# Attention in a fused kernel: the order inside a tile is scores, product, transposes; a unit's product falls wholly in the next unit; four input buffers

**Profiler page.** One profiled execution on the slowest core, in us unless ns is written; L12 is line 12 of the kernel. 1 busy time (PEld: TensorE's weight loads), 2 busy tenths in 40 slices (PEclk: granted clock), 3 DMA queues, 4 the chain that ended last, 5 costly groups with the idle time before them and its releaser, 6 DMA issues. The chain is left out here.

```text
span 1103.5 us, 20536 instructions
## 1 busy us (share of the span) xinstructions
PE 1042.8 (94%) x8494; PEld 905.4 (82%) x8494; DVE 452.2 (41%) x1077; ACT 402.5 (36%) x900; POOL 122.2 (11%) x230
## 2 busy tenths in 40 slices
PE   5558999999979999999999989999999999999998
PEld 2126666666659999999999988989898999999897
DVE  7946777777756223323322255212131212122121
ACT  6746677667654212112221154212121212212121
POOL 0014545544520000000000000000000000000000
PEclk9968999999999999999999999999999999999999
DMA  6760624435530720111021031101101010101000
GB/s 222 249 200 6 241 92 153 128 106 169 176 88 12 282 66 10 56 65 44 20 81 44 22 118 58 58 6 53 50 9 58 0 57 0 57 0 57 0 20 19
DMA packets 49879, 86.96 MB, mean 79 GB/s; under 512 B 7568, under 2 KB 29200, under 8 KB 49808
## 3 DMA queue, kind: packets, MB, share of 16 engines
q1 hardware_dynamic: 49808, 85.96, 23.6%
HBM read 56.18 MB, written 29.77 MB: 78 GB/s over the span
## 5 line engine op out<-in xcount | busy, mean ns | idle before, releaser
L955 PE MATMUL f_up<-f_x_h,f_up_h 128*128 128x288 f32 x576 | 171.3, 297 | 5.1 <-DVE f_up_l L896 5.1
L955 PE MATMUL f_up<-f_x_h,f_up_l 128*128 128x288 f32 x576 | 170.6, 296 | 0.0
L955 PE MATMUL f_up<-f_x_l,f_up_h 128*128 128x288 f32 x576 | 170.0, 295 | 0.0
L1114 DVE TENSOR_TENSOR f_prod<-f_up,f_gate 128x256 f32<-128x256 f32 x108 | 45.8, 424 | 277.7 <-ACT f_gate L1084 277.6
L1148 PE MATMUL f_up<-carried_y_h,f_up_h 128*128 128x256 f32 x480 | 135.3, 282 | 3.8 <-DVE f_up_l L1106 3.8
L1148 PE MATMUL f_up<-carried_y_l,f_up_h 128*128 128x256 f32 x480 | 136.1, 283 | 0.0
L1148 PE MATMUL f_up<-carried_y_h,f_up_l 128*128 128x256 f32 x480 | 135.2, 282 | 0.0
L668 PE MATMUL at_score<-ai_qkv 64*128 64x288 f32 x640 | 105.6, 450 | 21.5 <-DVE at_low L539 15.0
L668 PEld LDWEIGHTS at_score<-ai_qkv 64*128 64x128 f32 x640 | 59.5, 196 | 68.1 <-DVE at_low L539 45.8
L955 PEld LDWEIGHTS f_up<-f_x_h,f_up_h 128*128 128x128 f32 x576 | 108.6, 188 | 5.6 <-DVE f_up_l L896 5.6
L539 DVE CUSTOM_DVE_ANT_0 at_prob<-at_score,ai_bias 128x576 f32<-128x576 f32 x128 | 91.9, 755 | 48.5 <-PE at_score L668 48.5
(11 more groups left out here) (96 smaller groups left out, 1966.9 us busy)
## 6 DMA issues: line engine op xcount, KB each, us to landing
ai_qkv<-in_qkv SPq DMA_DIRECT2D x16, 928.0 KB, 5.3
scratch_bias<-weights_raw SPq DMA_DIRECT2D x36, 295.5 KB, 3.3
ai_bias<-scratch_bias SPq DMA_DIRECT2D x16, 288.0 KB, 3.9
weights_raw<-in_moe_w SPq DMA_DIRECT2D x3, 1536.0 KB, 7.7
scratch_yh<-y_high SPq DMA_DIRECT2D x16, 288.0 KB, 2.2
scratch_yl<-y_low SPq DMA_DIRECT2D x16, 288.0 KB, 2.6
out<-f_o_sb SPq DMA_DIRECT2D x18, 256.0 KB, 2.0
ai_bias<-scratch_bias SPq DMA_DIRECT2D x16, 256.0 KB, 3.8
```

The lines of the kernel that those rows point to most:

```text
L955: i = nc.tensor.matmul(up_ps[f % 2][m][:, 0:N], w[:, m * KD + k, f * P:f * P + P], x[e][:, k], start=(k == 0 and j == 0), stop=(k == KD - ...
L1114: nc.vector.tensor_tensor(prod[f % 2][:], up_ps[f % 2][1][:, 0:N], gate[f % 2][:], ALU.mult).then_inc(prod_done, 1)
```

**Timings so far.**

| what | value |
|---|---|
| three runs | 1106.15, 1108.05, 1109.76 us; median 1108.05 |
| the profiled execution | 1105.29 us, span 1103.5 us |
| busy over the span | PE 94%, PEld 82%, DVE 41%, ACT 36%, POOL 11% |
| 0 to 40 us | DVE busy 33.18, ACT 28.64, PE 23.84; DMA share 0.74 |
| 40 to 68 us | DVE busy 20.04, ACT 18.41, PE 14.31; DMA share 0.80 |
| 68 to 100 us | PE busy 23.27 of 32; granted clock 0.64 |
| 100 to 315 us (attention in its steady state) | PE busy 206.33 of 215, DVE 161.56, ACT 151.65, POOL 111.32; granted clock 1.00 |

**Computes.**

```python
def _attn_ref(q, k, v, w1, b1, w2):          # q, k, v: (4, 8, 576, 64), float32
    scores = scale * np.matmul(q, k.transpose(0, 1, 3, 2))
    ...
    scores = scores + bias.transpose(2, 0, 1)[None, :, :, :]      # (8, 576, 576), from positions
    scores = scores - np.max(scores, axis=-1, keepdims=True)
    attn = np.exp(scores)
    attn = attn / (np.sum(attn, axis=-1, keepdims=True) + 1e-09)
    return np.matmul(attn, v)

x = attn_out.transpose(0, 2, 1, 3).reshape(2304, 512)
h = np.maximum(np.maximum(x @ w1, x @ w2), x @ w3); y = h @ w_out            # d_ff 768
out = (1 / (1 + np.exp(-(y @ w_gate))) * (y @ w_val)) @ w_out2               # d_ff 1536
```

**Change tried.** The number of input buffers goes from three to four, and the load of a later unit is asked for accordingly. In a tile the piece of the product comes before the transposes, not behind them. The pieces are those of the unit before, in the order half 0 (two steps, three steps), half 1 (two, two, one). ScalarE empties the first half at tile 2 and the second at tile 0 of the unit after. The last unit's product follows the loop as a whole.

```diff
--- before.py
+++ after.py
@@ -316,7 +316,7 @@
-    LOADS = 3
+    LOADS = 4
     def __init__(self, nc, ctx, B, H, S, D, qkv, ident_dram, bias_dram, weights_dram, carried):
         space = Space(nc, ctx, "ai_")
@@ -402,7 +402,7 @@
     STEPS = FULL + 1
     WEIGHTS_AT = (0, 1, UNITS - B, UNITS - B + 1)
-    PRODUCT = {4: (0, 0, 0, 2), 0: (1, 0, 2, 5), 1: (1, 1, 0, 2), 2: (1, 1, 2, 4), 3: (1, 1, 4, 5)}
+    PRODUCT = {0: (0, 0, 2), 1: (0, 2, 5), 2: (1, 0, 2), 3: (1, 2, 4), 4: (1, 4, 5)}
     with ExitStack() as ctx:
         space = Space(nc, ctx, "at_")
         sb, ps, sem = space.sb, space.ps, space.sem
@@ -487,10 +487,10 @@
                         sp.wait_ge(biased, count_biased(u, i, 1))
                         given.load_bias(sp, u // B + 1, i)
-                if u and u + 2 < UNITS:
+                if u and u + given.LOADS - 1 < UNITS:
                     sp.wait_ge(summed, 2 * u)
-                    given.load(sp, u + 2)
+                    given.load(sp, u + given.LOADS - 1)
                 if u:
                     store(u - 1)
                 if u == UNITS - 2:
@@ -612,13 +612,14 @@
             exps(0, 1)
             for u in range(UNITS):
                 for i in range(TILES):
-                    if u and i == 1:
+                    if u and i == 2:
                         take_out(u - 1, 0)
-                    if u and i == 4:
-                        take_out(u - 1, 1)
+                    if u > 1 and i == 0:
+                        take_out(u - 2, 1)
                     if later(u, i, 2):
                         exps(*later(u, i, 2))
                     take_lower(u, i)
+            take_out(LAST - 1, 1)
             take_out(LAST, 0)
             take_out(LAST, 1)
@@ -694,13 +695,11 @@
                 for i in range(TILES):
                     if later(u, i, LEAD):
                         scores(*later(u, i, LEAD))
+                    if u:
+                        product(u - 1, *PRODUCT[i])
                     turn_tile(u, i)
-                    back, half, k0, k1 = PRODUCT[i]
-                    if u - back >= 0:
-                        product(u - back, half, k0, k1)
-            for i in range(TILES - 1):
-                _, half, k0, k1 = PRODUCT[i]
-                product(LAST, half, k0, k1)
+            for i in range(TILES):
+                product(LAST, *PRODUCT[i])
```

**Effect.** About level: a run takes 0.46% more time than it did.

The kernel after took 1112.65 us (median of 5 runs, 1110.99 to 1113.75), the kernel before 1107.42 us beside it (5 runs). The ratio is 1.0046, 95% interval 1.0027 to 1.0065: about 5 us slower.

What follows compares the result with a forecast made beforehand. Two nearly equal loops bound a tile: TensorE's work and the scores-VectorE ring. 0.45 us a unit, 7 us over 15 units, plus 1 us each for last product and fourth load: 1117, overlap-adjusted to 1115 us, range 1107 to 1122.

Steps and rivals of the forecast that it cites:

- the ring: Steady attention: scores fill two PSUM tensors, VectorE reads both, next scores may start; about 2.9 us, bounding a tile beside TensorE's work.
- The pairing of pieces and tiles: Steady attention: tile 0 gets two steps and waits, tile 1 three steps with full transposes, about 3.3 us; +0.25 us a unit.
- VectorE's later copies of the transposes: Steady attention: copies of 0.69 and 0.68 us end some 0.2 us after the next scores are ready; +0.15 us a unit.
- ScalarE's emptying of `outp`: Between the product's halves: one stretch of scores to hide in, mostly hidden; +0.05 us a unit.
- The later end of the last product: End of attention: the last product ends later, adding about 1 us.
- The fourth buffer: Early loads: a fourth puts 0.9 MB before the bias stores; +1 us allowed, nothing gained.
- The strongest way to the other side: Product to next scores: 0.2 us extra is TensorE switching, avoided by new order; about 1100 us; faster by over 0.3%: 0.16.
- overlap that it could not place: Across the summed waits: part of them overlap, so the forecast said 1115 us where the sum was 1117.

**Why the kernel became slower, and where the forecast of 1115 us was right.**

The forecast was 7 us slower, from a unit that would grow from 14.78 us to about 15.23; measured were 5.2 us (ratio 1.0046, interval 1.0027 to 1.0065). The direction and the main mechanism held, the terms were mis-sized in both directions.

The main cause: in each unit a tile takes the longer of two things, TensorE's own work, and the ring from the scores through VectorE's two passes over them to the next scores. The ring took 2.86 to 2.96 us in the kernel after; at tile 0 the first pass starts 1.38 us after the scores, the second 0.69 later and ends, with the limit read, 0.75 after that, and the next scores start 0.06 later, 2.88 in all. Before, the three-step piece stood in tile 0, whose transposes are short (0.40 us against 0.66), and tile 0 took 3.08 us. After, it stands in tile 1 with full transposes, which takes 3.39 us, while tile 0 can't fall under the ring and takes 2.88. A unit grows from 14.78 to 14.98 us, and the steady stretch from 207.06 to 210.05. Cutting the same half into three and two steps, with all else of the change kept, brought the unit back to 14.78 us. The change's new pieces with the old order inside the tile gave 14.98 us and a ratio of 1.0048. So in the steady stretch the pieces set it, not the order.

The points of the forecast one by one:

- The pairing of pieces and tiles was put at +0.25 us a unit. It is +0.20, all there is in the steady stretch: the mechanism is right. The size is partly luck. The tile from which the forecast read the ring (262.75 to 265.72 us) was held by TensorE's own work: VectorE was done 0.15 us before the next scores, not 0.06. And by the forecast's own tiles, about 3.1 us falling to the ring's 2.9 and 2.96 rising to about 3.3, it would be +0.14; tile 1 rose to 3.39.
- VectorE's later copies of the transposes were put at +0.15 us a unit. They cost nothing: at tile 4, the tightest, VectorE ends both copies and the reciprocal behind them and is idle for 0.16 us before the next scores. I had the two copies (0.69 and 0.68 us) end 0.2 us after the next scores could be read; in fact those scores reach VectorE only 1.38 us after they start (264.00 to 265.38), and the copies are done by then. With the transposes put back ahead of the product, so that the copies can start earlier, a unit was 14.98 us as well. This term is 2.25 of the 8.75 us that were added up, the largest that came to nothing.
- ScalarE's emptying of `outp` was put at +0.05 us a unit. There is a wait of 0.07 us at tile 2, but taking it away left the unit at 14.97 us, since the tile is at the ring anyhow. Instead it cost where nothing ran beside it: in the last unit TensorE waits 1.07 us for it, twice. Putting the copies one place earlier shortened the last stretch from 17.53 to 15.74 us; the ratio was then 1.0031 (1.0016 to 1.0046). The forecast had the wait, but in every unit and not at the end.
- The later end of the last product was put at 1 us. It is 1.2: two steps were hidden under the ring in unit 0's tile 4 and are uncovered now. By the traces 1.2 us of the stretch up to unit 1's first transposes are this (1.20 in a trace with the same operations there whose clock came back as early as before). The stretch from the last unit's first transposes on is 1.3 us longer, by the waits for `outp` net of what they hide.
- The fourth buffer was put at +1 us. Nothing of it was found: alone it gave a ratio of 1.0001 (0.9987 to 1.0016), whose interval doesn't exclude 1 us, with the first scores no later than before; the change with three buffers had a ratio of 1.0055 (1.0031 to 1.0079) and the same unit of 14.98 us.
- The strongest way to the other side was that the step from product to scores had a switching cost of its own, which the new order avoids, for 1100 us. Such a cost isn't there to be saved. With the same pieces, the five tiles from tile 0 on took 2.88, 3.34, 2.99, 2.88 and 2.88 us with the transposes first, and 2.88, 3.39, 2.96, 2.89 and 2.86 with the product first: 0.05 us lost in one tile, 0.03 won in the next, and a unit of 14.98 us either way.

The sum by the traces: 1.2 + 3.0 + 1.3 = 5.5 us beside 5.2 measured. Both edits together, three steps beside the short transposes and the earlier copies, gave 0.9997 (0.9983 to 1.0010): nothing over 0.1% is left. That the forecast's total lay only 2 us too high owes something to luck: its terms for VectorE's copies and for the buffer, 3.25 us, came to nothing, it took off 2 us for overlap that it could not place, and the 1.3 us at the end were put elsewhere.

The profiled pair shows 3.2 us more than the medians. Two tiles more ran at TensorE's lower clock in the profiled execution of the kernel after, with the same work asked of TensorE up to then: 2.1 us. In the thirteen traces the engine was back after five to eight tile distances at the low level, six in the kernel before and eight in the kernel after; a kernel that differs from the kernel after in its last unit alone was back after six, so this isn't the change. The Trainium skill, "TensorE: Matmul & The Clock Gate", section "What's actually happening", says that the point of return varies between runs of one kernel, by half a microsecond either way. The traces agree that it varies, but by more: between those two kernels, with the same operations up to then, by two tile distances of 3.93 us. The remaining 1.1 us lie behind attention and were not traced to a cause.

**What to carry to other kernels.**

Where an in-order engine runs a mix of pieces in each step and another engine's ring sets a floor on the step, work is free only below that floor: put the long piece beside the short one, and look at each step's distance rather than the sum, which here was the same before and after. A consumer wait that is hidden in the steady stretch comes out at the end, where nothing covers it: read the last unit by itself. And when a step sits just above the floor, a cut of sizes (256 and 320 columns in place of 288 and 288) can be tried before a new order.

**What the runs showed of the hardware.**

- A product step paid more in two pieces than in one: two one-step pieces 0.64 and 0.63 us from their starts to what followed, one two-step piece 1.12 us, at 2.4 GHz.
- The float32 product steps scale with their columns: the three-step piece from its start to the next scores took 1.61 us at 288 columns and 1.44 at 256, close to the 1.43 that the ratio of columns gives.
- TensorE's clock came back at different times after the same work (near 91 us before, near 98.7 us after, with engine and operations alike up to 91), worth 1.05 us for each tile distance at the lower level (3.93 against 2.88 us). Single runs of one kernel lay up to 7 us apart (1103.1 to 1110.0 for the kernel before), and most of the slowest of them show a lower mean granted clock (0.975 against 0.985); so effects of 1 to 3 us were read from the tile distances, and the ratios only bound them.
- In six of the thirteen traces VectorE waited 0.8 to 1.5 us, once, for a load of the bias, and a unit took up to 1.04 us longer; of two kernels that are alike up to the last unit one had the wait and the other not. Its cause is open.
